# Eighteen instead of sixteen weight slots in the second of two expert mixtures, with the splits scheduled two pieces further ahead

## The chip, the cores and the metric

The kernel runs on one core of a Trainium2 chip. Times are device microseconds (us). A core has five engines that run their own instruction streams and wait for each other by semaphores: TensorE (PE; its weight loads are shown as PEld), VectorE (DVE), ScalarE (ACT), GpSimd (POOL) and SyncE (SP). The metric is the median time of the whole kernel; before the change it is 667.7 us (three runs, 667.66 to 668.91).

## The reference

Three stages follow each other: attention in chunks of 64 rows (batch 4, 8 heads, 576 rows, 64 columns), a mixture of 8 experts with an output gate, and a second mixture with a capacity of 576 tokens for each expert. All is float32. N is 2304 tokens, D 512, F 1024.

```python
# attention, chunk by chunk
scores = scale * q_c @ k_c.T;  attn = softmax(scores);  x = attn @ v_c        # -> (2304, 512)
# first mixture
e = argmax(x @ w_gate);  gate = softmax(x @ w_gate)[e];  eom = sigmoid(x @ w_output_gate)[e]
x = gate * eom * (relu(x @ w1[e]) @ w2[e])
# second mixture: the same without eom; of each expert's tokens only the first 576 are kept
e = argmax(x @ w_gate);  gate = softmax(x @ w_gate)[e]
out = gate * (relu(x @ w1[e]) @ w2[e])    # 0 for tokens that are not kept
```

## The kernel before, in words

Attention comes first, then mixture m = 0, then m = 1. A mixture sorts its tokens by expert into tiles of 128 rows; each expert fills its last tile up with padding. From the reference's routing the second mixture has 448, 430, 192, 576 (658 cut to the capacity), 128, 256, 64 and 128 tokens for experts 0 to 7. That makes 4, 4, 2, 5, 1, 2, 1 and 1 tiles, 20 in all: tiles 0 to 3 belong to expert 0, 4 to 7 to expert 1, 8 and 9 to expert 2, 10 to 14 to expert 3, tile 15 to expert 4, 16 and 17 to expert 5, 18 to expert 6 and 19 to expert 7.

**Products.** float32 products are made of three passes: each operand is split into a high part (rounded to the type fp32r) and a low part (what is left), and PE adds high by high, low by high and high by low (lines 1165 to 1167). PE's step g makes: the transposes of the hidden rows of tile g (line 1187), the first product of tile g+1, the transposes of the gathered rows of tile g+2 (line 1160, `rows_T`), and the second product of tile g.

**Weights.** An expert's weights are 8 pieces of 512 KB: 4 of the first matrix (PW = 4), 4 of the second (PX = 8 in all). SP loads a piece into a ring of 4 buffers (line 414) as soon as POOL has finished the piece that was in that buffer. ACT copies its high part into a slot of `wh` (line 661, "cast"). POOL subtracts and writes the low part into the same slot of `wl` (line 459, "split"). There are 16 slots, so that piece c goes to slot c % 16, and two experts are resident. Pieces of the second mixture are counted here from 0 to 63: expert e has pieces 8e to 8e+7.

**When a slot is free.** `round_expert` makes ACT wait before the first four pieces of expert e until the first products of expert e-2 are all done (`h1_done`), and before its last four until the second products of e-2 are done (`y_done`).

**When POOL splits.** POOL also issues the indirect DMAs. For each step g it reads three numbers from `schedule`: it splits pieces lo to middle, then issues the scatter of a finished tile (tile g-1 in the second mixture, line 554), then the gather of tile g+3 (line 546), and then splits middle to hi. These run in order on one queue: a gather waits for every split that stands ahead of it. DVE works the numbers out (lines 842 to 862): pace is 8 times the tile's expert plus 12, plus 4 when the next tile belongs to another expert, plus 4 when the tile after next does or the previous one belongs to the same expert. hi of step g is pace of tile g, kept between 12 and 64; lo is hi of the step before; middle is lo + 4, or hi if that is less.

**Single buffers.** The gathered rows (`xg`) and the scaled result (`y`) have one buffer each. DVE makes `y` of tile g in step g (lines 923 and 927) after the scatter of tile g-1 has landed, and DVE's instructions for the next tile stand behind that.

**Second gate's rows.** While the first mixture runs, DVE also works out the second gate's logits from `wg2_rows`, 8 rows of 512 that are laid out on all partitions (line 968).

Of the kernel before, what the change touches and what calls it, by code (L numbers as in the profile page):

```python
# [13 lines left out]
P = 128  # L14
# [9 lines left out]
def build(nc, q, k, v, wg1, wog1, w1a, w2a, wg2, wg2_cols, w1b, w2b, cap, out):  # L24
# [21 lines left out]
    FIRST = PX  # L46
    LAG = 10
    SKIP = 4096
    SCALE = float(DH) ** -0.5
    assert S % CHUNK == 0 and N % (2 * P) == 0 and D == BANK and DH == CHUNK and F == 2 * BANK  # L50
    assert SKIP > N
# [5 lines left out]
    with ctx:  # L57
        def sb(name, shape, dt=F32):
            return ctx.enter_context(nc.sbuf_tensor(name, shape, dt))
# [64 lines left out]

        ring = sb("ring", [P, RING, PIECE])

        wh = sb("wh", [P, 2 * PX, PIECE], F32R)
        wl = sb("wl", [P, 2 * PX, PIECE], F32R)
        gidx = sb("gidx", [P, 1], I32)
        sidx = sb("sidx", [P, 1], I32)  # L130

# [1 line left out]
        with ExitStack() as attention:  # L133
            def early(name, shape, dt=F32):
                return attention.enter_context(nc.sbuf_tensor(name, shape, dt))

            vin = early("vin", [P, VS, 2, G, DH + 1])
            qin = early("qin", [P, QS, G, 2, 2, DH])
# [3 lines left out]
            pT = early("pT", [P, G, P])  # L142
            shifted = early("shifted", [P, G, 2, CHUNK])
            probs = early("probs", [P, G, 2, CHUNK])
            xrow = early("xrow", [P, XS, G, 2, DH])
            lgT = early("lgT", [P, P])
        with ExitStack() as routing:
# [30 lines left out]
        wg2_rows = sb("wg2_rows", [P, E, D])  # L178

        b01 = bank("b01", 2)  # L180
        b23 = bank("b23", 2)
# [101 lines left out]

        w1_dram = [w.rearrange("e (c p) f -> e p c f", p=P) for w in (w1a, w1b)]
        w2_dram = [w.rearrange("e (c b p) d -> e p c b d", p=P, b=PIECE // D) for w in (w2a, w2b)]

        def at(x, g):

            return x[:, g:g + 1] if isinstance(g, int) else x[:, bass.ds(g, 1)]

        def result_bank(eng, j):

            if isinstance(j, int):
                return b45[:, j % 2 * BANK:(j % 2 + 1) * BANK]
            return b45[:, bass.ds(eng.snap((j % 2) * BANK), BANK)]
# [134 lines left out]
        def _(pool):  # L430
# [16 lines left out]


            x1_tiles = x1.rearrange("(t p) d -> t p d", p=P)
            def low_parts(c, slot):  # L450

                pool.wait_ge(wh_here, c + 1)
                if isinstance(c, int):
                    w = c % (2 * PX)
                    src, high, low = ring[:, slot], wh[:, w], wl[:, w]
                else:
                    one = bass.ds(c % (2 * PX), 1)
                    src, high, low = ring[:, bass.ds(slot, 1), :], wh[:, one, :], wl[:, one, :]
                nc.gpsimd.tensor_tensor(low, src, high.bitcast(F32), ALU.subtract).then_inc(wl_here, 1)  # L459

# [13 lines left out]
            def split(lo, hi):  # L474
                with pool.If(lo < hi):
                    with pool.Fori(lo, hi) as c:
                        low_parts(pool.snap(c), c % RING)

            held = [0]

# [6 lines left out]
            for m in range(2):  # L487
# [70 lines left out]
                def step(g, ahead=True, first=False):  # L558
# [5 lines left out]
                    split(lo, middle)  # L564
# [4 lines left out]
                    split(middle, hi)  # L569

                def late_scatter(k):

# [25 lines left out]
        def _(act):  # L598
# [45 lines left out]
                if LAG <= t < LAG + FIRST:  # L644
                    round_first(t - LAG)

            def round_expert(m, e, used, between=None):


                mixture, last = used  # L650
                for i in range(PX):
                    if i == PW and between:
                        between()
                    if i == 0:
                        act.wait_ge(h1_done[mixture], last)
                    if i == PW:
                        act.wait_ge(y_done[mixture], last)
                    act.wait_ge(piece_in[i % RING], e * (16 * PX // RING) + 16 * (i // RING + 1 + PX // RING * E * m))
                    dst = wh[:, e * PX + i] if isinstance(e, int) else (
                        wh[:, bass.ds((e % 2) * PX + i, 1), :].rearrange("p a f -> p (a f)"))  # L660
# [12 lines left out]
            act.wait_ge(routed, 1)  # L673
            for u in range(XS):
                act.wait_ge(x_out[u], 16 * (NT // XS))
            act.dma_start(wg2_rows[:, :, :].rearrange("p e d -> p (e d)"),
                          wg2.rearrange("e d -> (e d)").unsqueeze(0).partition_broadcast(P)).then_inc(wg2_in, 16)
            act.dma_start(wgate2[:, :, :], wg2_cols.rearrange("(c p) e -> p c e", p=P)).then_inc(wg2_in, 16)
            for i in range(FIRST + RING, 2 * PX):
                round_first(i)  # L680
# [11 lines left out]
            round_expert(1, 1, (0, total), most_logits)  # L692
            exponentials(1)
            act.wait_ge(routed, 2)
            with act.Fori(2, E) as e:
                round_expert(1, e, (1, last_tile(act, e - 2, 1)))

        @block.vector
        def _(dve):
# [67 lines left out]
            for m in range(2):  # L767
# [79 lines left out]
                link(nc.vector.tensor_tensor(soon[:, 0:MT], soon[:, 0:MT], same[:, 0:MT], ALU.max))  # L847
                link(nc.vector.tensor_tensor(near[:, 0:MT], owner_f[:, 1:MT + 1], owner_f[:, 0:MT], ALU.is_gt))
                link(nc.vector.tensor_tensor(near[:, 0:MT], near[:, 0:MT], soon[:, 0:MT], ALU.add))
                link(nc.vector.tensor_scalar(near[:, 0:MT], near[:, 0:MT], float(PW), float(PX + PW), ALU.mult, ALU.add))  # L850
                link(nc.vector.scalar_tensor_tensor(out=pace[:, 0:MT], in0=owner_f[:, 0:MT], scalar=float(PX),
                                                    in1=near[:, 0:MT], op0=ALU.mult, op1=ALU.add))
                done = FIRST if m == 0 else (E + 1) * PX + PW
# [107 lines left out]
                def next_logits(j, experts):  # L961

                    dve.wait_ge(y_done[m], j + 1)
                    dve.wait_ge(y_here[m], j + 1)
                    for e in experts:
                        if e >= 2:
                            dve.wait_ge(next_lg_here, j * E + e - 1)
                        nc.vector.scalar_tensor_tensor(  # L968
                            out=unread[:, e % 2], in0=result_bank(dve, j), scalar=at(gates[m], j), in1=wg2_rows[:, e, :],
                            op0=ALU.mult, op1=ALU.mult, accum_out=next_lg[:, e:e + 1]).then_inc(next_lg_here, 1)  # L970

                def step(g, head=False, nearly=False, tail=False):
# [50 lines left out]
                        next_logits(g - 1, range(E // 2, E))  # L1023
                        scaled(g - 1)
                    if m == 0 and not reached(g, 1):
                        dve.wait_ge(wg2_in, 32)
                    if m == 1:
                        scaled(g)

# [3 lines left out]
        def _(pe):  # L1033
# [82 lines left out]
            for m in range(2):  # L1116
# [27 lines left out]
                def expert_of(j):  # L1144

                    e = pe.value_load(at(owner[m], j)[0:1, :], min_val=0, max_val=E - 1)
                    return pe.snap((e % 2) * PX), e * PX + PX * E * m

                def weights(x, first, i):

                    piece = bass.ds(first + i * BANK // PIECE, 1)
                    cols = slice(i * BANK % PIECE, i * BANK % PIECE + BANK)
                    return x[:, piece, cols].rearrange("p a f -> p (a f)")

# [73 lines left out]
                def step(g, head=False, nearly=False, tail=False):  # L1228
# [8 lines left out]
                    if tail:  # L1237
                        if m == 1:
                            second_product(g, *last_one, last_bank=last_bank)
                            return  # L1240
                        second_product(g, *last_one, halves=(0,), last_bank=last_bank)
                        late_turn(0)
                        second_product(g, *last_one, halves=(1,), last_bank=last_bank)
                        pe.wait_ge(wg2_in, 32)
# [47 lines left out]
```

## Time and profile before

| | |
|---|---|
| median of 3 runs | 667.7 us |
| the profiled execution, its own time | 666.6 us |
| its span, first to last instruction | 664.9 us |
| PE busy | 616.4 us (93%) |
| DVE, POOL, ACT busy | 439.0, 404.9, 186.2 us |
| mean granted clock of PE | 0.957 |
| second mixture's expert steps | 396.8 us to the end |

The times in timelines and windows are microseconds from the span's start. In a timeline each row begins with start and length in us; in brackets stands how long the engine was idle before it, and what ended that. In the windows the columns are: the stretch and its length, then busy time and number of instructions of PE, PEld, DVE, ACT and POOL, the granted clock of PE (1.00 is the full one), the share in which the DMA engines were busy, and GB/s. Queue rows such as ACTq or PEldq are instructions that the engine's sequencer handles itself.

### The profile page before, as it was taken

To read this page: it belongs to the slowest core of one execution; us is meant where nothing else is said; L and a number is where in the kernel's file an instruction comes from. 1 tells how busy PE (TensorE), PEld (TensorE's weight loads), DVE (VectorE), ACT (ScalarE), POOL (GpSimd) and SP (SyncE) were. 2 spreads that over 40 slices of the span, in tenths; PEclk is the share of its full clock that TensorE was granted. 3 is DMA by queue.
4 is the path that set the end of the run, shared out by engine and by line. 5 is a ranking of instruction groups with operands and counts; after the bars stand their busy time and mean duration, and the time that the engine had idled before them with its cause. 6 is when DMAs were issued, how large, how long until landed. Compare 5 with 4: busy or idle time off the path is not lost.

```text
span 664.9 us, 15000 instructions
## 1 busy us (share of the span) xinstructions
PE 616.4 (93%) x4186; PEld 497.1 (75%) x4187; DVE 439.0 (66%) x1011; ACT 186.2 (28%) x241; POOL 404.9 (61%) x274
## 2 busy tenths in 40 slices
PE   4898868999999999999999699999999999999696
PEld 3677645788888888888888467888888888888475
DVE  3988848468979999978989564544444354454142
ACT  2677862012231222224323300022023210223320
POOL 1111673484697539798996721663666862369964
PEclk9999985999999999999999659999999999999879
DMA  9999991497466235466664611532434733146631
GB/s 203 239 232 291 271 300 48 186 319 257 158 221 220 95 115 190 163 221 212 193 219 158 194 34 34 158 117 95 160 107 161 217 106 107 62 151 213 218 135 39
DMA packets 81997, 113.33 MB, mean 170 GB/s; under 512 B 30553, under 2 KB 48985, under 8 KB 81840
## 3 DMA queue, kind: packets, MB, share of 16 engines
q1 hardware_dynamic: 67616, 86.00, 43.5%
q0 software_dynamic: 7840, 24.64, 11.1%
q10 hardware_dynamic: 6512, 2.30, 1.3%
q8 instruction: 19, 0.31, 0.2%
q14 instruction: 10, 0.08, 0.0%
HBM read 94.05 MB, written 20.08 MB: 172 GB/s over the span
## 4 chain that ended last, share of the span: by engine, by line
PE 77%; DVE 8%; DMA 5%; issue 5%; ACT 2%; POOL 2%; POOLq 0%; ACTq 0%; DVEq 0%; SPq 0%
PE b L1165 20%; PE b L1166 20%; PE b L1167 20%; PE b L1187 5%; PE b L1072 3%; PE b L1160 3%; POOL wl L459 2%; DMA ring<-in_moe_w 1%; DVE qT L729 1%; DMA out<-y,sidx 1%; PE b L1113 1%; DVE kT L731 1%; PE b L1060 1%; DMA xg<-x,gather_at 1%; DVE xrow L742 1%
## 5 line engine op out<-in xcount | busy, mean ns | idle before, releaser
L459 POOL TENSOR_TENSOR wl<-ring,wh (+1 forms) x128 | 302.9, 2399 | 33.8 <-ACT wh L661 26.4
L661 ACT CAST wh<-ring 128x1024 f32 (+1 forms) x112 | 113.3, 1049 | 391.0 <-PE b L1167 276.1
L1165 PE MATMUL b<-wh,hTh 128*128 x320 | 131.2, 410 | 1.0 <-DVE hTl L914 1.0
L1165 PE MATMUL b<-wh,xTh 128*128 x320 | 130.0, 406 | 0.9 <-issue 0.9
L1167 PE MATMUL b<-wl,hTh 128*128 x320 | 127.5, 399 | 0.0
L1166 PE MATMUL b<-wh,hTl 128*128 x320 | 127.4, 398 | 0.0
L1166 PE MATMUL b<-wh,xTl 128*128 x320 | 127.3, 398 | 0.0
L1167 PE MATMUL b<-wl,xTh 128*128 x320 | 126.1, 394 | 0.0
L968 DVE SCALAR_TENSOR_TENSOR unread<-b,gates,wg_rows 128x512 f32<-128x512 f32 x144 | 99.3, 744 | 0.0
L884 DVE TENSOR_SCALAR h<-b 128x512 f32<-128x512 f32 x80 | 55.4, 696 | 52.4 <-PE b L1167 50.9
L923 DVE TENSOR_SCALAR sidx<-b 128x1 int32 (+1 forms) x38 | 6.2, 162 | 115.4 <-PE b L1167 53.9
L1167 PEld LDWEIGHTS b<-wl,hTh 128*128 128x128 f32 x320 | 60.9, 190 | 14.9
L1165 PEld LDWEIGHTS b<-wh,hTh 128*128 128x128 f32 x320 | 60.9, 190 | 14.2 <-issue 1.4
L1165 PEld LDWEIGHTS b<-wh,xTh 128*128 128x128 f32 x320 | 60.2, 188 | 14.9 <-issue 1.4
L546 POOL DMA_INDIRECT xg<-x,gidx x34 | 34.8, 1023 | 59.9 <-DVE gidx L889 52.8
L1167 PEld LDWEIGHTS b<-wl,xTh 128*128 128x128 f32 x320 | 60.2, 188 | 14.7
L1166 PEld LDWEIGHTS b<-wh,hTl 128*128 128x128 f32 x320 | 61.0, 191 | 12.9
L1166 PEld LDWEIGHTS b<-wh,xTl 128*128 128x128 f32 x320 | 60.3, 188 | 12.5
L908 DVE CAST hTh<-b 128x512 fp32r<-128x512 f32 x80 | 51.4, 682 | 10.0 <-PE b L1187 8.1
L914 DVE TENSOR_TENSOR hTl<-b,hTh 128x512 fp32r<-128x512 f32 x80 | 51.3, 680 | 0.1
L463 POOL DMA_DIRECT2D x<-xrow x18 | 10.1, 562 | 61.7 <-DVE xrow L742 61.7
L554 POOL DMA_INDIRECT out<-y,sidx x20 | 20.2, 1009 | 39.7 <-DVE y L927 37.8
(173 smaller groups left out, 668.5 us busy)
## 6 DMA issues: line engine op xcount, KB each, us to landing
ring<-in_moe_w SPq DMA_DIRECT2D x128, 512.0 KB, 3.4
vin<-in_v SPq DMA_DIRECT2D x72, 64.0 KB, 4.8
x<-xrow POOLq DMA_DIRECT2D x18, 256.0 KB, 5.5
out<-zeros SPq DMA_DIRECT2D x18, 256.0 KB, 3.2
qin<-in_q SPq DMA_DIRECT2D x6, 512.0 KB
kin<-in_k SPq DMA_DIRECT2D x6, 512.0 KB, 6.1
wg_rows<-in_moe_w_gate ACTq DMA_DIRECT2D x1, 2048.0 KB, 7.4
qin<-in_q SPq DMA_DIRECT2D x2, 384.0 KB
```

The costliest lines, as they stand in the source:

```text
L459: nc.gpsimd.tensor_tensor(low, src, high.bitcast(F32), ALU.subtract).then_inc(wl_here, 1)
L546: nc.gpsimd.indirect_dma_start(xg[:, 0:src.shape[1]], None, src, bass.IndirectOffsetOnAxis(ap=gidx[:, 0:1], axis=0), bounds_check=N - 1, o ...
L554: nc.gpsimd.indirect_dma_start(dst, bass.IndirectOffsetOnAxis(ap=sidx[:, 0:1], axis=0), y[:, 0:width], None, bounds_check=N - 1, oob_is_er ...
L661: nc.scalar.copy(dst, ring[:, i % RING]).then_inc(wh_here, 1)
L884: nc.vector.tensor_scalar_max(h[:, cols], ps_h[:, cols], 0.0).then_inc((h0_here, h1_here)[half][m], 1)
L908: nc.vector.tensor_copy(hTh[:, chunks, :], ps_hT[:, half * BANK:(half + 1) * BANK].rearrange("p (c t) -> p c t", t=P)).then_inc((hTh0_here ...
L914: nc.vector.tensor_tensor(hTl[:, chunks, :], ps_hT[:, half * BANK:(half + 1) * BANK].rearrange("p (c t) -> p c t", t=P), hTh[:, chunks, :] ...
L968: nc.vector.scalar_tensor_tensor(out=unread[:, e % 2], in0=result_bank(dve, j), scalar=at(gates[m], j), in1=wg2_rows[:, e, :], op0=ALU.mul ...
L1165: nc.tensor.matmul(dst, high, weights(wh, *wt), start=start, stop=False)
L1166: nc.tensor.matmul(dst, low, weights(wh, *wt), start=False, stop=False)
L1167: return nc.tensor.matmul(dst, high, weights(wl, *wt), start=False, stop=stop)
L1187: last = nc.tensor.transpose(ps_hT[:, c * P:(c + 1) * P], h[:, c * P:(c + 1) * P], ident[:, :])
```

## The change

In the second mixture the slots are counted modulo 18. Both `wh` and `wl` have 18 slots; slots 16 and 17 of the two are where the second gate's rows stand during the first mixture. The rows are loaded by two DMAs of 1 MB instead of one of 2 MB (semaphore value 48 instead of 32 with the columns). In `round_expert`, pieces 0 and 1 of expert e wait for the second products of expert e-3, pieces 2 to 5 for the first products of e-2, and pieces 6 and 7 for the second products of e-2; for expert 2, pieces 0 and 1 wait for nothing. PE computes four slot numbers for each expert, one for two pieces. The table that POOL follows has 2 added to each number of the second mixture. Tensors used only during attention are laid out so that the new slots lie over them.

```diff
+    SLOTS = 2 * PX + 2
...
+        def gate_rows(half):
+
+            return (wh, wl)[half][:, 2 * PX:SLOTS, :].rearrange("p a f -> p (a f)").bitcast(F32)
+
...
-                    one = bass.ds(c % (2 * PX), 1)
+                    one = bass.ds(c % (2 * PX) if m == 0 else (c + 8) % SLOTS, 1)
...
-                    if i == 0:
+                    if i == 0 and earlier is None:
                         act.wait_ge(h1_done[mixture], last)
-                    if i == PW:
+                    if i == PW and earlier is None:
+                        act.wait_ge(y_done[mixture], last)
+                    if i == 0 and earlier is not None and not isinstance(e, int):
+                        act.wait_ge(y_done[mixture], earlier)
+                    if i == SLOTS - 2 * PX and earlier is not None:
+                        act.wait_ge(h1_done[mixture], last)
+                    if i == PW + SLOTS - 2 * PX and earlier is not None:
                         act.wait_ge(y_done[mixture], last)
...
-            act.dma_start(wg2_rows[:, :, :].rearrange("p e d -> p (e d)"),
-                          wg2.rearrange("e d -> (e d)").unsqueeze(0).partition_broadcast(P)).then_inc(wg2_in, 16)
+            for half in range(2):
+                act.dma_start(gate_rows(half), wg2[half * E // 2:(half + 1) * E // 2].rearrange("e d -> (e d)").unsqueeze(0)
+                              .partition_broadcast(P)).then_inc(wg2_in, 16)
...
-            with act.Fori(2, E) as e:
-                round_expert(1, e, (1, last_tile(act, e - 2, 1)))
+            round_expert(1, 2, (1, last_tile(act, 0, 1)), earlier=0)
+            with act.Fori(3, E) as e:
+                round_expert(1, e, (1, last_tile(act, e - 2, 1)), earlier=last_tile(act, e - 3, 1))
...
-                link(nc.vector.tensor_scalar(near[:, 0:MT], near[:, 0:MT], float(PW), float(PX + PW), ALU.mult, ALU.add))
+                link(nc.vector.tensor_scalar(near[:, 0:MT], near[:, 0:MT], float(PW),
+                                             float(PX + PW + m * (SLOTS - 2 * PX)), ALU.mult, ALU.add))
...
-                    return pe.snap((e % 2) * PX), e * PX + PX * E * m
+                    if m == 0:
+                        first = pe.snap((e % 2) * PX)
+                        return [first + 2 * k for k in range(PX // 2)], e * PX
+                    return [pe.snap((e * PX + 2 * k) % SLOTS) for k in range(PX // 2)], e * PX + PX * E
...
-                    piece = bass.ds(first + i * BANK // PIECE, 1)
+                    n = i * BANK // PIECE
+                    piece = bass.ds(first[n // 2] + n % 2, 1)
```

ACT's loop over the second mixture's experts, before (one pass: pieces 0 to 7 of expert e, experts 2 to 7):

```order
L326 TENSOR_LOAD ends
L326 ISA x2
L658 ISA [waits h1_done1]
L661 ISA [waits piece_in0]
L661 COPY wh<-ring 128x1024
...
L658 REGISTER_ALU [waits y_done1]
L661 ISA [waits piece_in0]
L661 COPY wh<-ring 128x1024
```

The same loop now (experts 3 to 7; expert 2 stands ahead of it, written out):

```order
L332 TENSOR_LOAD ends
L332 ISA x3
L332 TENSOR_LOAD ends
L332 ISA x2
L670 ISA [waits y_done1]
L676 ISA [waits piece_in0]
L676 COPY wh<-ring 128x1024
...
L676 ISA [waits piece_in2,h1_done1]
L676 COPY wh<-ring 128x1024
...
L676 ISA [waits piece_in2,y_done1]
L676 COPY wh<-ring 128x1024
```

Between the second and the third copy behind the wait for y_done now stand the end of one pass and the start of the next, with one more load from `ends`; before, all four copies behind a wait stood in one pass.

ACT at the loads of the second gate's rows, in the first mixture, before:

```order
L609 CAST wh<-ring 128x1024 [waits piece_in3]
L676 DMA wg_rows<-in_moe_w_gate 128x4096 [waits x_out1,x_out2,x_out0,routed]
L678 DMA wgate<-in_moe_w_gate_cols 128x4x8
L609 CAST wh<-ring 128x1024 [waits piece_in0]
L609 CAST wh<-ring 128x1024 [waits piece_in1]
```

And now:

```order
L615 CAST wh<-ring 128x1024 [waits piece_in3]
L692 DMA wh<-in_moe_w_gate 128x2048 [waits x_out1,x_out2,x_out0,routed]
L692 DMA wl<-in_moe_w_gate 128x2048
L694 DMA wgate<-in_moe_w_gate_cols 128x4x8
L615 CAST wh<-ring 128x1024 [waits piece_in0]
```

One DMA of twice the width has become two, at the same place and behind the same waits. On PE, DVE, POOL and SP the same instructions stand in the same order as before, with other addresses, slot numbers and table values.

## Rows read from the trace of the kernel before

**Rows 1.** Windows: the second mixture's steps, PE's gap, and the time behind it.
```profile
396.83:623.94 227.11, 226.23 (x1082) 184.41 (x1080) 103.80 (x189) 41.12 (x42) 135.85 (x77) 1.00 0.42 133
623.94:632.67 8.73, 1.12 (x5) 0.72 (x5) 3.18 (x6) 2.97 (x3) 8.22 (x6) 0.75 0.69 232
632.67:638.69 6.02, 6.01 (x15) 4.72 (x16) 2.67 (x6) 0.00 (x0) 5.09 (x3) 0.51 0.63 211
```

**Rows 2.** Timeline of PE from 604 us to its last product.
```profile
604.76 1.04 PE L1187 MATMUL b<-ident,h 128*128 128x128 f32 x8
...
617.29 1.04 PE L1187 MATMUL b<-ident,h 128*128 128x128 f32 x8
...
623.55 0.39 PE L1167 MATMUL b<-wl,xTh 128*128 x1
630.52 1.12 PE L1160 MATMUL b<-ident,xg 128*128 128x128 f32 x4 [6.58 <-DMA xg<-x,gidx]
632.67 0.79 PE L1165 MATMUL b<-wh,hTh 128*128 x1 [1.04 <-DVE hTl L914]
...
641.02 1.03 PE L1187 MATMUL b<-ident,h 128*128 128x128 f32 x8
...
659.34 0.40 PE L1167 MATMUL b<-wl,hTh 128*128 x1
```

**Rows 3.** Timeline of POOL from 594 us.
```profile
594.02 9.50 POOL L459 TENSOR_TENSOR wl<-ring,wh  x4 [4.90 <-ACT wh L661]
...
604.99 1.03 POOL L546 DMA_INDIRECT xg<-x,gidx  x1 [0.30 <-issue]
606.04 18.88 POOL L459 TENSOR_TENSOR wl<-ring,wh  x8
625.09 1.01 POOL L554 DMA_INDIRECT out<-y,sidx  x1 [0.17 <-issue]
626.41 1.02 POOL L546 DMA_INDIRECT xg<-x,gidx  x1 [0.30 <-issue]
...
652.45 1.01 POOL L554 DMA_INDIRECT out<-y,sidx  x1 [0.17 <-issue]
```

**Rows 4.** Timeline of ACT, the two bursts of casts ahead of that run.
```profile
574.09 3.90 ACT L661 CAST wh<-ring 128x1024 f32 x4 [40.27 <-PE b L1167]
592.59 3.90 ACT L661 CAST wh<-ring 128x1024 f32 x4 [14.60 <-PE b L1167]
```

**Rows 5.** Timeline of DVE, the results that wait for a scatter.
```profile
629.43 0.16 DVE L923 TENSOR_SCALAR sidx<-b 128x1 int32 x1 [15.78 <-DMA out<-y,sidx]
...
655.58 0.15 DVE L923 TENSOR_SCALAR sidx<-b 128x1 int32 x1
...
660.00 0.16 DVE L923 TENSOR_SCALAR sidx<-b 128x1 int32 x1 [3.62 <-DMA out<-y,sidx]
```

**Rows 6.** Timeline of POOL, the second mixture's first two steps.
```profile
403.98 1.00 POOL L523 DMA_INDIRECT xg<-x,gather_at  x1 [6.98 <-PE b L1160]
412.53 1.00 POOL L546 DMA_INDIRECT xg<-x,gidx  x1 [7.56 <-DVE gidx L889]
414.40 9.47 POOL L459 TENSOR_TENSOR wl<-ring,wh  x4 [0.87 <-issue]
```

**Rows 7.** Timeline of DVE, the same two steps.
```profile
404.66 1.28 DVE L908 CAST hTh<-b 128x512 fp32r<-128x512 f32 x2
...
417.69 1.28 DVE L908 CAST hTh<-b 128x512 fp32r<-128x512 f32 x2
```

**Rows 8.** One line's instructions: 326 from 400 us, and 1165 in 417 to 580 us.
```profile
L326 ACTq TENSOR_LOAD <-ends x5: 276/282/287, 455.4 to 619.3; - x5
...
L1165 PEldq FUSED_REGOPS  x222: 46/55/125, 417.0 to 579.9; - x111
```

**Rows 9.** Instructions of the second gate's rows: count, ns, first and last start.
```profile
L968 DVE SCALAR_TENSOR_TENSOR unread<-b,gates,wg_rows x144: 726/744/752, 141.9 to 362.8; 128x512 f32<-128x512 f32 x144
...
L676 ACTq DMA_DIRECT2D wg_rows<-in_moe_w_gate x1: 351/351/351, 113.8 to 113.8; - x1
```

More of the change, by code:

```diff
@@ L48, in build @@
     SKIP = 4096
+    SLOTS = 2 * PX + 2
     SCALE = float(DH) ** -0.5
     assert S % CHUNK == 0 and N % (2 * P) == 0 and D == BANK and DH == CHUNK and F == 2 * BANK
-    assert SKIP > N
+    assert SKIP > N and E * D == 4 * PIECE and E * PX % SLOTS + 8 == SLOTS
     x1 = nc.dram_tensor("x1", (N, D), F32, kind="Internal").ap()
@@ L135, in early @@
                 return attention.enter_context(nc.sbuf_tensor(name, shape, dt))
+            early("wh_room", [P, 2 * PX, PIECE], F32R)
+            qin = early("qin", [P, QS, G, 2, 2, DH])
+            early("wl_room", [P, 2 * PX, PIECE], F32R)
+            xrow = early("xrow", [P, XS, G, 2, DH])
+            pT = early("pT", [P, G, P])
             vin = early("vin", [P, VS, 2, G, DH + 1])
-            qin = early("qin", [P, QS, G, 2, 2, DH])
             kin = early("kin", [P, QS, G, 2, 2, DH])
@@ L141, in build @@
             kT = early("kT", [P, G, 2 * P])
-            pT = early("pT", [P, G, P])
             shifted = early("shifted", [P, G, 2, CHUNK])
             probs = early("probs", [P, G, 2, CHUNK])
-            xrow = early("xrow", [P, XS, G, 2, DH])
             lgT = early("lgT", [P, P])
+        wh = sb("wh", [P, SLOTS, PIECE], F32R)
+        wl = sb("wl", [P, SLOTS, PIECE], F32R)
         with ExitStack() as routing:
@@ L177, in build @@
         late_lg = sb("late_lg", [P, 2, NT, E])
-        wg2_rows = sb("wg2_rows", [P, E, D])
         b01 = bank("b01", 2)
@@ L449, in _, with low_parts @@
             x1_tiles = x1.rearrange("(t p) d -> t p d", p=P)
-            def low_parts(c, slot):
+            def low_parts(c, slot, m=0):
                 pool.wait_ge(wh_here, c + 1)
                 if isinstance(c, int):
-                    w = c % (2 * PX)
+                    w = c % (2 * PX) if m == 0 else (c - E * PX) % SLOTS
                     src, high, low = ring[:, slot], wh[:, w], wl[:, w]
                 else:
-                    one = bass.ds(c % (2 * PX), 1)
+                    one = bass.ds(c % (2 * PX) if m == 0 else (c + 8) % SLOTS, 1)
                     src, high, low = ring[:, bass.ds(slot, 1), :], wh[:, one, :], wl[:, one, :]
@@ L472, in due, with split @@
                 return lo, middle, hi
-            def split(lo, hi):
+            def split(m, lo, hi):
                 with pool.If(lo < hi):
                     with pool.Fori(lo, hi) as c:
-                        low_parts(pool.snap(c), c % RING)
+                        low_parts(pool.snap(c), c % RING, m)
             held = [0]
@@ L556, in scatter, with step @@
                                                  bounds_check=N - 1, oob_is_err=False).then_inc(y_out[m], 16)
-                def step(g, ahead=True, first=False):
+                def step(g, ahead=True, first=False, m=m):
                     lo, middle, hi = due(m, g)
@@ L563, in step @@
                         scatter(g - behind)
-                    split(lo, middle)
+                    split(m, lo, middle)
                     if reached(g, behind) and not first:
@@ L568, in step @@
                         gather(g + 3)
-                    split(middle, hi)
+                    split(m, middle, hi)
                 def late_scatter(k):
@@ L645, in _, with round_expert @@
                     round_first(t - LAG)
-            def round_expert(m, e, used, between=None):
+            def round_expert(m, e, used, between=None, earlier=None):
                 mixture, last = used
@@ L653, in round_expert @@
                         between()
-                    if i == 0:
+                    if i == 0 and earlier is None:
                         act.wait_ge(h1_done[mixture], last)
-                    if i == PW:
+                    if i == PW and earlier is None:
[5 more added lines that the diff above has]
+                    if i == PW + SLOTS - 2 * PX and earlier is not None:
                         act.wait_ge(y_done[mixture], last)
                     act.wait_ge(piece_in[i % RING], e * (16 * PX // RING) + 16 * (i // RING + 1 + PX // RING * E * m))
-                    dst = wh[:, e * PX + i] if isinstance(e, int) else (
-                        wh[:, bass.ds((e % 2) * PX + i, 1), :].rearrange("p a f -> p (a f)"))
+                    if isinstance(e, int):
+                        dst = wh[:, (e * PX + i) % SLOTS]
+                    else:
+                        one = bass.ds((e % 2) * PX + i if m == 0 else (e * PX + i) % SLOTS, 1)
+                        dst = wh[:, one, :].rearrange("p a f -> p (a f)")
                     nc.scalar.copy(dst, ring[:, i % RING]).then_inc(wh_here, 1)
@@ L968, in next_logits @@
                         nc.vector.scalar_tensor_tensor(
-                            out=unread[:, e % 2], in0=result_bank(dve, j), scalar=at(gates[m], j), in1=wg2_rows[:, e, :],
+                            out=unread[:, e % 2], in0=result_bank(dve, j), scalar=at(gates[m], j), in1=gate_rows(e * 2 // E)[:, e % (E // 2) * D:(e % (E // 2) + 1) * D],
                             op0=ALU.mult, op1=ALU.mult, accum_out=next_lg[:, e:e + 1]).then_inc(next_lg_here, 1)
@@ L1025, in step @@
                     if m == 0 and not reached(g, 1):
-                        dve.wait_ge(wg2_in, 32)
+                        dve.wait_ge(wg2_in, 48)
                     if m == 1:
@@ L1243, in step @@
                         second_product(g, *last_one, halves=(1,), last_bank=last_bank)
-                        pe.wait_ge(wg2_in, 32)
+                        pe.wait_ge(wg2_in, 48)
                         late_product(0)
```

2 lines of the change are left out of this document (removed).

## The prediction, made before the changed kernel ran

> **What bounds the kernel now.** I read the windows first, to see where in the second mixture PE is not busy; only that mixture is counted differently. From 396.8 to 623.9 us PE works for 226.23 of 227.11 us at the full clock [rows 1]: nothing that waits for weights costs anything there. Then come 8.73 us with 1.12 us of work, and 6.02 us at a granted clock of 0.51, the lower of the two levels, 1.2 GHz [rows 1]. So the whole prize lies in one gap, and in what stands behind it until the end.
>
> The timeline of PE says what the gap is. Step 17 begins at 617.29 and step 18 at 641.02, 23.73 us, where the step before took 617.29 - 604.76 = 12.53 us: 11.20 us are lost. PE makes the first product of tile 18 until 623.9 and waits 6.58 us for gathered rows (tile 19), then 1.04 us for the low part of the hidden rows from DVE [rows 2]. It never waits for a weight. Both waits lead to POOL. POOL issued the scatter of tile 15 at 625.09 and the gather of tile 19 at 626.41, straight after a row of splits [rows 3]; DVE could start the result of tile 16 only at 629.43, when that scatter had landed [rows 5], and the hidden rows that PE waits for stand behind that result in DVE's order.
>
> So the question is when POOL's run before that gather begins and how many splits are in it. It begins at 594.02, after 4.90 us of waiting for ACT [rows 3]; ACT waited for PE's last second product of expert 3 (tile 14, step 14) and cast from 592.59 on [rows 4]. From there on POOL is without a pause: 4 splits, 9.50 us; scatter and gather up to 606.04; 8 splits, 18.88 us; scatter at 625.09 [rows 3]. Twelve splits, 28.4 us, stand between the release and the gather.
>
> **The change part by part.** *The schedule.* The tiles by expert give the table's numbers (lo, middle, hi; pieces of the second mixture from 0):
>
> ```
> step     before          now
> 0        12 12 12        12 14 14
> 14       40 44 44        42 46 46
> 15       44 48 52        46 50 54
> 16       52 56 56        54 58 58
> 17       56 60 60        58 62 62
> 18       60 64 64        62 64 64
> ```
>
> Every row moves by two at both ends, and so keeps its number of splits, save the first (two more) and the last (two fewer). Between step 15's start and the gather in step 16 there are 4 + 4 + 4 splits before and 4 + 4 + 4 now.
>
> *What releases the run.* Before, its first piece is 44, the fifth of expert 5, and waits for expert 3's second products. Now it is 46, the seventh of expert 5. Its wait is the seventh's, again expert 3's second products. The two new slots did free 44 and 45 earlier, with expert 3's first products (the burst at 574.09 [rows 4]), but the table puts exactly these two into step 14's row, in place of 40 and 41. So the run starts at 592.59 + 1.4 = 594.0 as before. Inside it, 48 and 49 are free by the same event, 50 to 57 wait for expert 4's products, all done within step 15, that is by 604.76 [rows 2], before POOL comes to them. The other rows shift with their waits in the same way: 16 to 19 before, 18 to 21 now, both behind expert 0's first products, and so on. Change at the gap: 0.0 us.
>
> *The two splits moved to step 0.* They stand ahead of the gather of tile 3. POOL is idle between the gather that ends at 403.98 + 1.00 = 404.98 and 412.53, waiting for DVE's row numbers [rows 6]. A split takes 9.47 / 4 = 2.37 us and the first one starts 0.87 us after a DMA [rows 6]: 404.98 + 0.87 + 4.74 = 410.6, 1.9 us before the gather is due. Cost 0; the cover is that idle time, and beyond 1.9 us it would push the gather one for one, which PE uses only in the step after.
>
> DVE works in the same time. Two of its casts take 1.28 us with POOL idle (404.66) and 1.28 us beside a split (417.69) [rows 7], so I put no slowing on either side. The Trainium skill ("SBUF — State Buffer", section "Who interferes with whom") has a rule that sounds against this move: DVE and GpSimd share one pair of SBUF ports, and where both need it the second one is blocked for the other's whole instruction. By that rule taken broadly, step 0 could lose up to the two splits' 4.74 us, and the sum would be +4.7 instead of 0. The same section exempts DVE instructions with at most one SBUF input outside its two-port modes; these casts read PSUM, and the equal 1.28 us agree with the exemption.
>
> *The two splits taken from step 18.* Before, four splits stand ahead of the scatter of tile 17 at 652.45 [rows 3]; two fewer put it at 652.45 - 4.74 = 647.7. What is late next: DVE's result of tile 18 starts at 655.58 without idle time before it [rows 5], so DVE's own work holds it as well. The last result, at 660.00, waits for the scatter before it, but PE's last product ends at 659.34 + 0.40 = 659.74 [rows 2, 5]. The gain is between 0 and 0.26 us; I take 0.1, since the scatter of tile 18 hardly moves.
>
> *ACT's loop.* A burst behind a second-product wait is now the last two pieces of an expert, a loop end, and the first two of the next. What is added in the middle is one pass over the loop's head with two loads of 0.28 us [rows 8] and some register instructions. POOL needs the third cast when two splits are done, 594.02 + 4.74 = 598.8; the second cast ends at 592.59 + 3.90 / 2 = 594.5; a cast takes 3.90 / 4 = 1.0. So 598.8 - 594.5 - 1.0 = 3.3 us are free for it. Cost 0; beyond 3.3 us each microsecond delays the gather by one.
>
> *PE's slot numbers.* One address in each pair of pieces takes a modulo more, 6 of about 17 fused register instructions in a step (222 in 13 steps [rows 8]); for DVE, ACT and POOL the modulo merely changes from 16 to 18. The trace has no modulo by 18 on PE. From below: 0, since the queue runs ahead of the array (0.88 us idle in 227 us [rows 1]). From above: each costs the whole spread of that row, 125 - 46 = 79 ns, with nothing hidden: 6 x 20 x 0.079 = 9.5 us. I take 0, nearer to the window in which the many fused instructions cost nothing.
>
> *Gate rows.* One DMA issue more on ACT's queue, 0.35 us at 113.8; the rows are first read at 141.9 [rows 9], and DVE's wait for them stands about one step ahead of that. Cost 0. The rows' new place changes no instruction's length that I can name.
>
> Sum against the profiled execution: span 664.9 - 0.1 = 664.8, and 666.6 - 0.1 = 666.5 for its own time. The three runs' median is 1.1 us above that execution, so the forecast is 667.6 us: no change that can be measured. About 0.2% (1.3 us) is what a measurement of this kernel can tell from none.
>
> **The rivals.** *A, faster: the two slots take two splits out of the run before the gather.* It speaks for this that the gap hangs on exactly those splits, and that 44 and 45 are free 18.5 us earlier (574.09 against 592.59 [rows 4]). Against it: the table moves every row along. If it went so, scatter and gather would be 4.74 us earlier and PE's product would begin at 627.9 instead of 632.67; 662.9 us. If the shorter gap also kept the clock up, all but about 4 of the 11.2 us would go: 660.4 us.
>
> *B, slower: PE's queue becomes the bound.* Place: the address instructions ahead of every second piece; it decides from the point where the queue no longer runs ahead of the array. For it: an added operation in 6 places of each step, in a loop in which PE has no other reserve. Against it: no idle time before those products in 227 us. Price up to 9.5 us, half of it taken as typical: 667.6 + 4.7 = 672.3 us.
>
> *C, slower: the loop end inside ACT's burst takes over 3.3 us.* Say 5 us: +1.7, 669.3 us. Against it: the loads' 0.28 us.
>
> *D, slower: DVE and POOL shut each other out in step 0*, two splits' length, 672.3 us; the equal casts speak against it.
>
> *E: the tables' shift doesn't do what I read*, with the run released elsewhere; either sign, some microseconds.
>
> **How the numbers follow.** The forecast, the gap stays, has 0.78; A 0.08; B 0.06; C 0.03; D 0.02; E 0.03. Within the forecast the time lies between 666.6 and 668.6, from the tail's 0.26, and from the runs' own spread (667.66 to 668.91); 0.05 of it falls below and 0.03 above the 0.2%. Faster: 0.08 + 0.04 + 0.02 = 0.14. Slower: 0.06 + 0.03 + 0.02 + 0.02 + 0.01 = 0.14. Same: 0.72. The range takes in C's price and half of A's smaller gain: 665.2 to 669.6.
>
> **What would show it.** In the new profile POOL should have two splits near 406 us; four near 594 and then eight in one row, with the scatter at about 625.1 and the gather at about 626.4; PE should again idle 6 to 7 us before the transposes of gathered rows, and run some 6 us at 0.51 behind it; before the scatter of tile 17 two splits instead of four. I am wrong if the row before that gather has six splits or the gather comes near 621.7 (A), if the products of the steps are no longer 12.53 us apart (B), if POOL waits for a cast inside the run (C), or if step 0's casts last longer than 1.28 us (D).

## The result, and the profile after

The changed kernel takes 664.37 us (median of 20 runs, 661.25 to 668.44); the kernel before, beside it, 667.68 us (20 runs, 665.97 to 672.04). The ratio is 0.9941, with a 95% interval of 0.9924 to 0.9958: 0.6% faster, 3.3 us. The forecast was 667.6 us and no measurable change, with a range that began at 665.2. The time came out below that range, and the gain, though small, is clear of none.

The profiled execution has a span of 662.4 us (664.9 before). The place that the prediction was about looks much as it said. First the timeline of POOL; in each row start, length, engine, line, operation, tiles, count, and in brackets the idle time ahead and what ended it:

```profile
405.95 4.76 POOL L465 TENSOR_TENSOR wl<-ring,wh  x2
...
593.13 9.48 POOL L465 TENSOR_TENSOR wl<-ring,wh  x4 [4.64 <-ACT wh L676]
...
605.15 18.83 POOL L465 TENSOR_TENSOR wl<-ring,wh  x8
624.15 1.01 POOL L560 DMA_INDIRECT out<-y,sidx  x1 [0.17 <-issue]
625.46 1.02 POOL L552 DMA_INDIRECT xg<-x,gidx  x1 [0.30 <-issue]
...
640.46 4.76 POOL L465 TENSOR_TENSOR wl<-ring,wh  x2 [3.43 <-ACT wh L676]
645.37 1.01 POOL L560 DMA_INDIRECT out<-y,sidx  x1 [0.16 <-issue]
```

Two splits stand in step 0; four and then eight splits stand ahead of the gather, released by ACT at 593.13 (594.02 in [rows 3]); two instead of four stand ahead of tile 17's scatter. The timeline of PE has the same gap as [rows 2], 6.37 and 1.42 us where 6.58 and 1.04 stood:

```profile
429.91 1.03 PE L1209 MATMUL b<-ident,h 128*128 128x128 f32 x8
...
436.76 0.48 PE L1187 MATMUL b<-wh,hTh 128*128 x1
437.08 0.39 PE L1188 MATMUL b<-wh,hTl 128*128 x1
...
442.09 0.40 PE L1189 MATMUL b<-wl,hTh 128*128 x1
442.33 1.04 PE L1209 MATMUL b<-ident,h 128*128 128x128 f32 x8
...
616.21 1.04 PE L1209 MATMUL b<-ident,h 128*128 128x128 f32 x8
...
629.24 1.11 PE L1182 MATMUL b<-ident,xg 128*128 128x128 f32 x4 [6.37 <-DMA xg<-x,gidx]
...
631.77 0.79 PE L1187 MATMUL b<-wh,hTh 128*128 x1 [1.42 <-DVE hTl L932]
...
638.70 1.03 PE L1209 MATMUL b<-ident,h 128*128 128x128 f32 x8
```

What the prediction did not have is in the first of these rows, from 429.91 to 442.33: a step lasts 442.33 - 429.91 = 12.42 us, not 12.53, and the 24 matmuls of its second product take 442.09 - 436.76 = 5.33 us from the first start to the last. The same step in the kernel before, timeline of PE:

```profile
429.29 1.04 PE L1187 MATMUL b<-ident,h 128*128 128x128 f32 x8
430.08 0.48 PE L1165 MATMUL b<-wh,xTh 128*128 x1
...
435.55 0.39 PE L1167 MATMUL b<-wl,xTh 128*128 x1
...
436.14 0.48 PE L1165 MATMUL b<-wh,hTh 128*128 x1
436.46 0.39 PE L1166 MATMUL b<-wh,hTl 128*128 x1
...
441.59 0.40 PE L1167 MATMUL b<-wl,hTh 128*128 x1
441.82 1.04 PE L1187 MATMUL b<-ident,h 128*128 128x128 f32 x8
```

Before it was 5.45 us; the first product (xTh) took 5.47 us and still does. The first two starts are 0.32 us apart in both; the other 22 intervals have a mean of 233 ns before and 228 ns now. Over all steps the medians are 5.447 and 5.330 us, in both mixtures: 0.117 us, and with 39 second products 4.6 us. PE's waits have hardly changed; it is busy for less time with the same work.

The windows by the stretches of [rows 1] (length, then busy time of PE, PEld, DVE, ACT, POOL with counts, granted clock, DMA share, GB/s):

```profile
397.65:623.00 225.35, 224.34 (x1080) 184.47 (x1080) 103.72 (x189) 43.51 (x44) 140.44 (x79) 1.00 0.43 139
623.00:631.77 8.77, 1.11 (x4) 0.72 (x5) 3.15 (x6) 2.94 (x3) 8.26 (x6) 0.77 0.70 233
631.77:637.00 5.23, 5.22 (x17) 4.24 (x18) 2.70 (x6) 0.00 (x0) 5.06 (x3) 0.73 0.32 101
```

The 2.5 us between the spans are made up so. The second mixture begins 0.8 us later (397.65 against 396.83); its steps up to the gap are 1.8 us shorter (225.35 against 227.11); the gap is the same (8.77 and 8.73); from there to the next step's start 1.4 us are won (638.70 - 631.77 = 6.93 against 641.02 - 632.67 = 8.35), with a granted clock of 0.73 in most of it, where 0.51 stood; the end is 0.2 us shorter. The 1.4 us cannot be put down to the change: in the profiles of e1, e2 and e3 (the experiments below) the same piece takes 8.46, 8.40 and 7.29 us, in no order that goes with slots or layout. The first mixture's 20 second products save 2.3 us too, yet the second mixture starts later. In part that is traced: the first product begins 0.7 us later (117.34 against 116.65), and this window of the first mixture has a granted clock of 0.57, a mean of the two levels 1.2 and 2.4 GHz, where the kernel before had 1.00 in the same window:

```profile
125.57:129.00 3.43, 3.43 (x13) 2.99 (x14) 3.29 (x8) 0.00 (x0) 3.05 (x2) 0.57 0.21 76
```

Such stretches fall differently from one execution to the next, so sizes are taken from the medians, not from one pair of spans.

### The profile page after: what moved, and what is told of

Same layout as the page of the kernel before. It is cut to its first block, busy times and chain, and to the rows that moved or that the text cites. A ratio compares the mean times of both kernels' runs of the same rounds, so it can differ in the third digit from the quotient of the medians.

```text
span 662.4 us, 15021 instructions
## 1 busy us (share of the span) xinstructions
PE 612.4 (92%) x4186; PEld 497.4 (75%) x4187; DVE 438.9 (66%) x1011; ACT 186.6 (28%) x241; POOL 405.5 (61%) x274
## 4 chain that ended last, share of the span: by engine, by line
PE 69%; DVE 11%; DMA 7%; issue 6%; POOL 3%; ACT 3%; POOLq 1%; DVEq 0%; ACTq 0%; SPq 0%
PE b L1187 18%; PE b L1189 18%; PE b L1188 18%; PE b L1209 4%; POOL wl L465 3%; PE b L1090 3%; PE b L1182 2%; DMA x<-y,sidx 2%; DMA ring<-in_moe_w 1%; DVE qT L746 1%; DVE kT L748 1%; PE b L1078 1%; DMA xg<-x,gather_at 1%; DMA out<-y,sidx 1%; ACT wh L676 1%
## 5 line engine op out<-in xcount | busy, mean ns | idle before, releaser
L1187 PE MATMUL b<-wh,hTh 128*128 x320 | 128.8, 403 | 1.6 <-DVE hTl L932 1.4
L1189 PE MATMUL b<-wl,hTh 128*128 x320 | 125.7, 393 | 0.0
L1188 PE MATMUL b<-wh,hTl 128*128 x320 | 125.4, 392 | 0.0
L986 DVE SCALAR_TENSOR_TENSOR unread<-b,gates,wl 128x512 f32<-128x512 f32 x72 | 49.7, 745 | 0.0
L986 DVE SCALAR_TENSOR_TENSOR unread<-b,gates,wh 128x512 f32<-128x512 f32 x72 | 49.6, 744 | 0.0
```

The source lines that it names most:

```text
L986: nc.vector.scalar_tensor_tensor(out=unread[:, e % 2], in0=result_bank(dve, j), scalar=at(gates[m], j), in1=gate_rows(e * 2 // E)[:, e % ( ...
L1187: nc.tensor.matmul(dst, high, weights(wh, *wt), start=start, stop=False)
L1188: nc.tensor.matmul(dst, low, weights(wh, *wt), start=False, stop=False)
L1189: return nc.tensor.matmul(dst, high, weights(wl, *wt), start=False, stop=stop)
```

## The experiments

Why did the second product get shorter? Its matmuls are the same. The change lays out the SBUF (the on-chip memory that the engines read) anew. These lines of the diff, not shown above, declare wh and wl behind gidx and sidx, which stood behind them before:

```diff
-        wh = sb("wh", [P, 2 * PX, PIECE], F32R)
-        wl = sb("wl", [P, 2 * PX, PIECE], F32R)
         gidx = sb("gidx", [P, 1], I32)
         sidx = sb("sidx", [P, 1], I32)
...
+        wh = sb("wh", [P, SLOTS, PIECE], F32R)
+        wl = sb("wl", [P, SLOTS, PIECE], F32R)
```

So wh starts at byte 49088 of a partition, no longer 49024, and the hidden rows' high part hTh at 196544, no longer 180160. The theory of place: the product's spacing hangs on where the weights and rows lie. It has two rivals: eighteen slots and the shifted splits themselves make the gain, or PE's new code for the slot numbers does. Three kernels tell these apart; a fourth tests rival A's size. These four ran on one chip.

**e1: the kernel before, with gidx and sidx ahead of the weights.**

```diff
-        wh = sb("wh", [P, 2 * PX, PIECE], F32R)
-        wl = sb("wl", [P, 2 * PX, PIECE], F32R)
         gidx = sb("gidx", [P, 1], I32)
         sidx = sb("sidx", [P, 1], I32)
+        wh = sb("wh", [P, 2 * PX, PIECE], F32R)
+        wl = sb("wl", [P, 2 * PX, PIECE], F32R)
```

> The kernel before; only the two 4-byte index tensors are laid out ahead of wh instead of behind wl, so that wh and wl start 64 bytes later (49088 instead of 49024, 114624 instead of 114560) and hTh stays at 180160. In the changed kernel's profile the 24 matmuls of a second product take 5.33 us from first to last start in both mixtures, against 5.45 before; first products 5.47 in both. Theory P (place: the second products are faster because of where wh/wl lie against hTh/hTl): 5.33 here too, 39 x 0.117 = 4.5 us less at most, total 663 to 664.5. Theory C (PE's new slot-number code): 5.45, 667.7. Theory S (slots and table): 667.7.

Measured: 664.9 us, ratio 0.9941 (0.9915 to 0.9968), the very ratio of the whole change. Sixteen slots, the old table, the old waits, the old code on PE; only the addresses differ. The timeline of PE, first and last matmul of one second product:

```profile
434.82 0.48 PE L1165 MATMUL b<-wh,hTh 128*128 x1
...
440.15 0.39 PE L1167 MATMUL b<-wl,hTh 128*128 x1
```

5.33 us, as in the changed kernel.

**e2: the changed kernel, with wh and wl back at 49024.**

```diff
-        gidx = sb("gidx", [P, 1], I32)
-        sidx = sb("sidx", [P, 1], I32)
...
         wh = sb("wh", [P, SLOTS, PIECE], F32R)
         wl = sb("wl", [P, SLOTS, PIECE], F32R)
+        gidx = sb("gidx", [P, 1], I32)
+        sidx = sb("sidx", [P, 1], I32)
```

> The mirror: the changed kernel with the two index tensors laid out behind wl, so that wh and wl start at 49024 and 122752, 64 bytes earlier; hTh stays at 196544, all else as changed. Theory P: second products back to 5.45 us, total 667 to 668.5. Theories C and S: 5.33 us, 664.4.

Measured: 667.3 us, ratio 0.9984 (0.9963 to 1.0006). With all that the change does but the 64 bytes, the gain cannot be told from none. The timeline of PE:

```profile
435.69 0.47 PE L1187 MATMUL b<-wh,hTh 128*128 x1
...
441.13 0.40 PE L1189 MATMUL b<-wl,hTh 128*128 x1
```

5.44 us: the long spacing is back. Both rivals fall with these two: e1 has neither the slots nor the new code and is short, e2 has both and is long.

**e3: the changed kernel's layout, with sixteen slots, the old waits and the old table.**

```diff
-                    w = c % (2 * PX) if m == 0 else (c - E * PX) % SLOTS
+                    w = c % (2 * PX)
...
-            round_expert(1, 2, (1, last_tile(act, 0, 1)), earlier=0)
-            with act.Fori(3, E) as e:
-                round_expert(1, e, (1, last_tile(act, e - 2, 1)), earlier=last_tile(act, e - 3, 1))
+            with act.Fori(2, E) as e:
+                round_expert(1, e, (1, last_tile(act, e - 2, 1)))
...
-                                             float(PX + PW + m * (SLOTS - 2 * PX)), ALU.mult, ALU.add))
+                                             float(PX + PW), ALU.mult, ALU.add))
```

> The changed kernel with 16 slots in use, the waits of before and the table of before; layout, the gate rows' two DMAs and PE's list of slot numbers stay. Theory P (and C): 5.33 us a second product, total 664.4. Theory S: 667.7.

Measured: 665.32 us, ratio 0.9942 (0.992 to 0.9963); 5.330 us for the second product. The layout alone gives the whole result.

**e4: the changed kernel, without the two in the table.** The slots stay; the splits are scheduled as before.

```diff
-                                             float(PX + PW + m * (SLOTS - 2 * PX)), ALU.mult, ALU.add))
+                                             float(PX + PW), ALU.mult, ALU.add))
```

> The changed kernel without the +2 in the table: 18 slots, but POOL's rows as before (40-44, 44-48-52, 52-56). Pieces 44 and 45 are then free since expert 3's first products, and step 15's row can begin before PE's second product of tile 14 ends. If the gap hangs on the run of twelve splits released by that product, as the prediction has it, two of them move ahead of the release: scatter and gather of tile 19 4.7 us earlier than in the changed kernel (near 620.7), 4.7 us less idle PE time, total 664.4 - 4.7 = 659.7, up to 2 less if the low clock goes with it. If the run does not begin earlier: 664.4.

Measured: 660.08 us, ratio 0.9859 (0.9832 to 0.9885). This is the prediction's point seen from the other side: now the two slots do take two splits out of the run. The timeline of POOL:

```profile
586.65 1.02 POOL L552 DMA_INDIRECT xg<-x,gidx  x1 [0.30 <-issue]
588.72 9.46 POOL L465 TENSOR_TENSOR wl<-ring,wh  x4 [1.05 <-issue]
...
600.70 18.86 POOL L465 TENSOR_TENSOR wl<-ring,wh  x8
619.73 1.01 POOL L560 DMA_INDIRECT out<-y,sidx  x1 [0.17 <-issue]
621.04 1.02 POOL L552 DMA_INDIRECT xg<-x,gidx  x1 [0.30 <-issue]
```

And the timeline of PE:

```profile
615.38 1.04 PE L1209 MATMUL b<-ident,h 128*128 128x128 f32 x8
...
625.36 1.11 PE L1182 MATMUL b<-ident,xg 128*128 128x128 f32 x4 [3.32 <-DMA xg<-x,gidx]
...
627.52 0.79 PE L1187 MATMUL b<-wh,hTh 128*128 x1 [1.05 <-DVE hTl L932]
...
634.83 1.04 PE L1209 MATMUL b<-ident,h 128*128 128x128 f32 x8
```

The run of splits no longer waits for ACT; it follows POOL's gather at 586.65 ("issue" stands ahead of it, where ACT stood). The gather that PE waits for comes at 621.04 instead of 625.46. Of these 4.4 us, 0.8 come from the whole step, which begins earlier (615.38 instead of 616.21); the other 3.6 us are less than the two splits' 4.74, since POOL was busy with the gather ahead of the run until 587.67. PE idles 4.37 us instead of 7.79, and the step with the gap takes 634.83 - 615.38 = 19.45 us instead of 22.49. So the splits' shift in the table cancelled what the slots could give. Against e3, which has this layout and neither slots nor shift, that is 665.32 - 660.08 = 5.2 us; against the changed kernel, 4.3 us by the medians (664.37 - 660.08). The prediction's prices for rival A were 4.7 us, and 7.2 with the clock kept up.

**The relation.** Place can mean the weights' own offset, or how it stands to that of the rows. In the changed kernel the hidden rows start at the same offset as the weights modulo 512 (the remainder of the byte address divided by 512); the first product's rows do not. e5, e6 and e8 keep e4's edit and move the first product's rows; e7 leaves the weights of the kernel before where they were and moves its hidden rows.

```diff
+        sb("room", [P, 104])
         xTh = sb("xTh", [P, DC, P], F32R)
```

That is e5 (416 bytes); e6 has 8 words (32 bytes) there, e8 has 40 (160 bytes). e7, in the kernel before:

```diff
+        sb("room", [P, 112])
         hTh = sb("hTh", [P, FC, P], F32R)
```

> The changed kernel with the table of before, as e4_table_unshifted, and 416 unused bytes ahead of xTh, so that xTh and xTl stand 448 bytes above a multiple of 512, as wh, wl, hTh and hTl do. Theory R (relation: a product runs at the short spacing where stationary rows and moving weights start at the same offset, modulo 128 or 512): first products fall from 5.47 to 5.33 us, 40 x 0.14 = 5.6 us, total 660.1 - 5.6 = 654.5. Theory A (the weights' own start decides): first products stay at 5.47, 660.

Measured: 656.36 us, ratio 0.9819 (0.9789 to 0.9849); the first product fell from 5.472 to 5.339 us, as in these rows of PE's timeline:

```profile
428.52 0.47 PE L1188 MATMUL b<-wh,xTh 128*128 x1
...
433.86 0.39 PE L1190 MATMUL b<-wl,xTh 128*128 x1
```

The second rose a little, from 5.330 to 5.347. The time is 3.7 us under e4's, which ran on another chip; the expectation had 5.6.

> The same with 32 unused bytes: xTh and xTl are 64 above a multiple of 128, as the weights, but 64 above a multiple of 512, where the weights are 448 above one. Theory R with 128: 5.33 us, 654.5. Theory R with 512: 5.47, 660. Theory A: 5.47, 660.

Measured: 660.13 us, ratio 0.9882 (0.9853 to 0.9912); the time of e4. The first product takes 5.432 us, which is near the long spacing and was foretold by neither theory:

```profile
428.54 0.48 PE L1188 MATMUL b<-wh,xTh 128*128 x1
...
433.96 0.39 PE L1190 MATMUL b<-wl,xTh 128*128 x1
```

> The kernel before with wh and wl where they were (49024 and 114560, 384 above a multiple of 512) and 448 unused bytes ahead of hTh, which then stands 384 above a multiple of 512 as well. Theory R: second products 5.33 us as in e1_before_shift64, total 663 to 665. Theory A: 5.45, 667.7.

Measured: 664.18 us, ratio 0.9934 (0.9909 to 0.9959), with the weights where they always were; so what counts is how rows and weights stand to each other. The second product in PE's timeline:

```profile
437.25 0.48 PE L1166 MATMUL b<-wh,hTh 128*128 x1
...
442.58 0.40 PE L1168 MATMUL b<-wl,hTh 128*128 x1
```

> As e5_xTh_equal512 with 160 unused bytes ahead of xTh: xTh and xTl start 192 above a multiple of 256, as the weights do, and 192 above a multiple of 512, where the weights are 448 above one. If an equal offset modulo 256 is enough: first products 5.34 us from first to last start as in e5, total 656. If it takes 512: between 5.43 (equal modulo 128 alone, e6) and 5.47, total 660.

Measured: 659.22 us (4 runs), ratio 0.9841 (0.9776 to 0.9906). The time lies between the two that were expected, and four runs do not decide. The rows do: the first product takes 5.339 us, as with 512:

```profile
430.56 0.47 PE L1188 MATMUL b<-wh,xTh 128*128 x1
...
435.90 0.39 PE L1190 MATMUL b<-wl,xTh 128*128 x1
```

So far the shorter first product had gained less time than the rows promise (e5 against e4, and e8). Three more runs on one chip: e9 is the kernel before with 192 bytes ahead of hTh and 160 ahead of xTh, so that both products have equal offsets; e10 and e11 are e4 and e5 once more.

```diff
+        sb("room", [P, 48])
         hTh = sb("hTh", [P, FC, P], F32R)
...
+        sb("room2", [P, 40])
         xTh = sb("xTh", [P, DC, P], F32R)
```

> The kernel before, with 192 bytes of room ahead of hTh and 160 more ahead of xTh: wh stays at 49024 (128 modulo 256), hTh at 180352 and xTh at 206208 are 128 modulo 256 as well. Theory (both products run at the short spacing when rows and weights start equal modulo 256): second products 5.33 to 5.35 us, first products 5.34 us in 24 matmuls, steps 12.29 us; 39 x 0.11 + 40 x 0.13 = 9.5 us less work on PE, of which the two experiments so far kept about two thirds: ratio 0.986 to 0.991. Rival 1 (the first product's shorter run gives nothing, since something else comes in its place): ratio 0.993 to 0.995, as with the hidden rows alone. Rival 2 (the relation needs the new kernel's order of the weights): both products stay at 5.45 and 5.47 us, ratio 1.000.

Measured: 659.98 us, ratio 0.9908 (0.9888 to 0.9927), beside 667.15 for the kernel before. The interval leaves out what the hidden rows alone would give by rival 1 (0.993 to 0.995), and the ratio is at the weak end of the theory's. Both products are short; PE's timeline:

```profile
433.72 0.48 PE L1167 MATMUL b<-wh,hTh 128*128 x1
...
439.07 0.39 PE L1169 MATMUL b<-wl,hTh 128*128 x1
...
440.09 0.47 PE L1167 MATMUL b<-wh,xTh 128*128 x1
...
445.43 0.39 PE L1169 MATMUL b<-wl,xTh 128*128 x1
```

> The kernel after without the two in the table, once more, beside the next one on the same chip. Expected by every theory: ratio 0.984 to 0.988, first products 5.47 us; it is the base of the comparison.

> The same with 416 bytes of room ahead of xTh (equal modulo 512 with the weights), beside the former on the same chip. Theory: first products 5.34 us, 40 x 0.13 = 5.2 us less work on PE, all but the part that stands in gaps kept: 3 to 5 us under the former, ratio to before 0.977 to 0.981. Rival (first products do not bound the time): within 1 us of the former.

Measured: 659.59 us, ratio 0.9904 (0.9882 to 0.9925), for e10, a smaller gain than expected and than e4, the same kernel, had; 654.75 us, ratio 0.9812 (0.9791 to 0.9833), for e11, at the edge of what was expected. The difference on one chip is 4.8 us, and the 40 first products save 40 x 0.133 = 5.3 us: most of it arrives, as far as six and five runs can tell, which spread over 5 us each. The two profiled spans, 654.5 and 655.5 us, do not show it; one execution each is too few for that. e11's kernel is the fastest here.

These three runs also price the slots once more. e9 and e11 have both products short; e11 has the slots, the new waits and the old table besides, and is 659.98 - 654.75 = 5.2 us faster, as e4 was against e3.

Where rows and weights start, in bytes modulo 512, the largest power of two (up to 512) modulo which the two are equal, and what the 24 matmuls take from the first start to the last (the median of all steps; e9's two were 5.330 and 5.311 us in the first mixture, 5.347 and 5.340 in the second):

| kernel, product | weights | rows | equal modulo | us |
|---|---|---|---|---|
| before, second | 384 | 448 | 64 | 5.447 |
| before, first | 384 | 32 | 32 | 5.470 |
| e2, second | 384 | 448 | 64 | 5.446 |
| after, second | 448 | 448 | 512 | 5.330 |
| after, first | 448 | 32 | 32 | 5.472 |
| e7, second | 384 | 384 | 512 | 5.330 |
| e6, first | 448 | 64 | 128 | 5.432 |
| e8, first | 448 | 192 | 256 | 5.339 |
| e5, first | 448 | 448 | 512 | 5.339 |
| e9, second | 384 | 128 | 256 | 5.344 |
| e9, first | 384 | 384 | 512 | 5.335 |

Neither place decides by itself: weights at 384 are short in e7 and long before, weights at 448 short and long in the changed kernel, rows at 448 long before and short after.

## Why the prediction was wrong, point by point

**The step that failed** is a term that the sum put at nothing without a reason: the new addresses of what TensorE reads. The prediction's one word on places is the last sentence on the gate rows: "The rows' new place changes no instruction's length that I can name." It speaks of the second gate's rows alone. The weights and the hidden rows move too, have no term, no bounds and no rival, and their move was the whole result: it puts both at the same offset, and each of 39 second products takes 0.117 us less, 4.6 us in all, in the first mixture too, whose waits and splits are as before. Nothing asked what it would be worth if every matmul's interval changed by a few ns, though with 24 x 79 matmuls 1 ns makes 1.9 us. The prediction's own sign for rival B, steps no longer 12.53 us apart, did come, but from the other side: 12.42. In the kernel before, PE's starts held no more than a hint: first and second product have the same number of matmuls, and took 5.47 and 5.45 us. That spread, 0.023 us, would make 0.9 us for 39 products; the change made 4.6.

**Where the run of splits begins, and rival A.** Right. The run begins with its release by ACT, has four and eight splits, and the gap's two waits are 7.79 us (7.62 before). e2 shows it in the time: slots and table without the new offsets leave it at 0.9984 (0.9963 to 1.0006). e4 shows the reason from the other side: with the old table the run begins 4.4 us earlier, 3.6 of them against PE's step. Rival A was the right mechanism, but for the kernel without the table's shift. Only the low clock behind the gap was shorter than foretold, 5.23 us at 0.73 instead of some 6 at 0.51.

**PE's slot numbers (rival B).** No cost. Steps of 12.42 us, and PE busy for 224.34 of 225.35 us before the gap; the changed kernel and e3, with the modulo by 18 and by 16, have ratios of 0.9941 and 0.9942, and e1, with PE's old code, 0.9941. Nearly as many fused register instructions stand at the line as in [rows 8], 225 for 222 in the same window; the longest is 157 ns, not 125:

```profile
L1187 PEldq FUSED_REGOPS  x225: 46/51/157, 417.3 to 579.8; - x113
```

**ACT's loop end (rival C).** No cost shows: inside the run POOL's four and eight splits last as long as before, 9.48 and 18.83 us, with no wait for a cast.

**Step 0 (rival D).** No cost. The two splits stand at 405.95 to 410.71, 2.68 us ahead of the gather; the two casts at 405.50, all but the first 0.45 us of them beside a split, take 1.28 us, as the ones without a split did [rows 7]. The exemption that the prediction read in the Trainium skill ("SBUF — State Buffer", section "Who interferes with whom") held here:

```profile
405.50 1.28 DVE L926 CAST hTh<-b 128x512 fp32r<-128x512 f32 x2
...
418.43 1.28 DVE L926 CAST hTh<-b 128x512 fp32r<-128x512 f32 x2
```

**The tail.** As small as foretold. From step 18's start to the end 0.2 us are gone, which is as much as the shorter second products there would give; none of it can be put down to the two splits fewer ahead of tile 17's scatter.

**Open.** Why equal offsets shorten the interval was not settled; the runs show the relation, not its mechanism. With 39 products, 0.117 us each make 4.6 us; the medians differ by 3.3 us, and the ratio's interval makes 2.8 to 5.1, so how much of it arrives was not settled. That e5's second product is 0.017 us longer than the changed kernel's, and that two runs of e4's kernel on different chips gave 0.9859 and 0.9904, is not explained either. Part of the first mixture's saving does not appear in the one profiled execution.

## What to carry to other kernels

When a diff adds, drops or reorders buffers, list the addresses of what TensorE reads before and after it, and give every matmul's interval a term of its own in the sum. The spread between like products of one trace is too small a bound for it: here it was 0.023 us, and the change 0.117. Where a kernel is bound by its matmuls, a few bytes of room that bring rows and weights to equal offsets are worth a run: in this kernel 352 bytes (e9) gained 7.2 us (667.15 - 659.98), more than the 5.2 us that the slots are worth without the table's shift. And where a change frees a resource and moves the schedule along by the same amount, test the resource without the shift: e4 kept what the shift had cancelled.

## What the runs showed of the hardware

The interval between fp32r matmuls of 512 columns depended on where their two operands start in a partition. With rows and weights at equal offsets modulo 256 or 512, 24 matmuls took 5.31 to 5.35 us; equal modulo 128 but not 256, 5.432; equal modulo 32 or 64 but not 128, 5.446 to 5.473: medians, at the full granted clock. These runs hold six differences of the two offsets; other ones, other widths and other types were not tried, and neither was another kernel.
